# Folding after the first transform stage instead of before it, with eight input and eight staging buffers

### Which function is being tuned?

```python
X = np.fft.fft(x, axis=1)          # x: (2, 3008, 256)
x = np.fft.fft(X, axis=2).real     # then rows flattened: (6016, 256)
h = x @ moe_w_in                   # (256, 2048)
g = np.where(h >= 1, h, np.where(h <= -1, 0.0, (h + 1) ** 2 / 4))
x = g @ moe_w_out                  # (2048, 256)
h = x @ moe2_w_in
return np.maximum(0.01 * h, h) @ moe2_w_out
```

### What does the change do?

The raw x goes to TensorE as it was loaded, with one buffer for each of the eight chunks; the rows of padding are set to zero in those buffers once, by VectorE and GpSimd in turn. The fold and the edge copy are made on z after it is read back, into new tiles `zf`. Batch 0's staging ring has eight buffers instead of four. The order of the transfers in the prologue, and the slots of some operations, move with it. Cut to its core:

```diff
+        zf = [sb(f"zf{q}", [P, 2, D], F32) for q in range(2)]
...
-        x_raw = [sb(f"x_raw{i}", [NB, CH, D], F32, early) for i in range(RING)]
-        x_eo = [sb(f"x_eo{i}", [P, CH, D], F32, early) for i in range(2)]
+        x_raw = [sb(f"x_raw{i}", [P, CH, D], F32, early) for i in range(6)]
         c_raw = sb("c_raw", [P, 2, CW], F32, early)
         wi_raw, wo_raw = sb("wi_raw", [P, 2, FF], F32, early), sb("wo_raw", [P, FB, D], F32, early)
-        x_eo += [sb("x_eo2", [P, CH, D], F32, early)]
-        f_raw = sb("f_raw", [P, P], F32, early)
-        s1 = [sb(f"s1_{i}", [96, 2, 512], F32, early) for i in range(RING)]
-        x_eo += [sb("x_eo3", [P, CH, D], F32, early)]
-        m_row = sb("m_row", [1, 512], F32, early)
+        x_raw += [sb(f"x_raw{i}", [P, CH, D], F32, early) for i in range(6, NCH)]
+        s1 = {0: sb("s1_0", [96, 2, 512], F32, early)}
+        f_raw, m_row = sb("f_raw", [P, P], F32, early), sb("m_row", [1, 512], F32, early)
+        for i in (2, 3, 1, 4, 5, 6, 7):
+            s1[i] = sb(f"s1_{i}", [96, 2, 512], F32, early)
         early.close()
...
-            return c % RING if c < NCH else c % 2
+            return c if c < NCH else c % 2
...
             def load_x(c):
-                bt, i, b = c // NCH, c % NCH, c % RING
-                if c >= RING:
-                    sp.wait_ge(x_even, c - RING + 1)
-                    sp.wait_ge(x_odd, c - RING + 1)
-                    sp.wait_ge(x_edge, c - RING + 1)
+                bt, i, b = c // NCH, c % NCH, c % NCH
+                if bt == 0:
+                    sp.wait_ge(x_pad[b % 2], b // 2 + 1)
+                else:
+                    sp.wait_ge(st1_done, i + 1)
                 for rows in (slice(0, XCUT), slice(XCUT, NB)):
                     sp.dma_start(x_raw[b][rows, :, :], x_v[bt * NB + rows.start:bt * NB + rows.stop,
                                                            i * CH:(i + 1) * CH, :]).then_inc(x_in[b], 16)
...
-            for c in range(RING):
+            for c in range(NCH):
                 load_x(c)
             sp.dma_start(c_raw[:], coltf.rearrange("(k p) c -> p k c", p=P)).then_inc(c_in, 16)
             load_wi(0)
-            for c in range(RING, NCH):
-                load_x(c)
-            load_wo(0)
+            for c in range(4):
+                store_stage1(c)
             load_wi(1)
+            for c in range(4, NCH):
+                store_stage1(c)
             for q in range(2):
                 load_tw(q, q)
-            for c in range(NCH):
-                store_stage1(c)
+            load_wo(0)
             store_m(0)
-            for b in range(RING):
-                sp.wait_ge(s1_out[b], 16 * NCH // RING)
+            for b in range(NCH):
...
             load_wi(2)
             load_wi(3)
-            for c in range(NCH, NCH + 2):
+            load_m(1)
+            load_wo(1)
+            for c in range(NCH, NCH + 4):
                 load_x(c)
-            load_m(1)
-            for t in range(1, QUARTERS):
+            for t in range(2, QUARTERS):
                 load_wo(t)
-            for c in range(NCH + 2, NCH + RING):
+            for c in range(NCH + 4, 2 * NCH):
                 load_x(c)
...
             def slot(g, j, bt):
-                if FOLD_SLOT.get(g - 1, (0, 0))[1] == 1:
-                    store_m(FOLD_SLOT[g - 1][0])
-                c = batch1_chunk(g, 3)
-                if c is not None and c + RING < 2 * NCH:
-                    load_x(c + RING)
-                c = batch1_chunk(g, 4)
+                if FOLD_SLOT.get(g - 2, (0, 0))[1] == 1:
+                    store_m(FOLD_SLOT[g - 2][0])
+                c = batch1_chunk(g, 5)
                 if c is not None:
                     store_stage1(c)
-                if FOLD_SLOT.get(g - 2, (0, 0))[1] == 1:
-                    load_m(FOLD_SLOT[g - 2][0])
+                if FOLD_SLOT.get(g - 3, (0, 0))[1] == 1:
+                    load_m(FOLD_SLOT[g - 3][0])
                 if g in (8, 10):
...
                 q = half_tile(g, 5, 6)
                 if q is not None:
                     m = 2 * (g // FB + 1) + q + 2 * j
+                    sp.wait_ge(z_fold, m - 1)
+                    sp.wait_ge(z_edge, m - 1)
+                    load_z(m, q)
                     sp.wait_ge(st2_done, m - 1)
-                    load_z(m, q)
                     load_tw(m, q)
...
         def _(pool):
-            for b in range(RING):
-                nc.gpsimd.memset(x_eo[b][R1:P, :, :], 0.0).then_inc(x_pad, 1)
+            for b in range(1, NCH, 2):
+                nc.gpsimd.memset(x_raw[b][R1:P, :, :], 0.0).then_inc(x_pad[1], 1)
...
             def stage1(c):
-                pe.wait_ge(x_edge, c + 1)
-                pe.wait_ge(x_even, c + 1)
-                pe.wait_ge(x_odd, c + 1)
+                pe.wait_ge(x_in[c % NCH], 32 * (c // NCH) + 32)
                 if c >= NCH:
                     pe.wait_ge(s1_copied, c)
...
                     last = mm((p_y1 if c < NCH and c % 2 == 0 else p_y2)[a][:], f_raw[:],
-                              x_eo[s1_buf(c)][:, rows, :].rearrange("p n d -> p (n d)"), start=True, stop=True)
+                              x_raw[c % NCH][:, rows, :].rearrange("p n d -> p (n d)"), start=True, stop=True)
...
             def stage2(m, q, tile, first):
                 pe.wait_ge(t_in[q], 16 * (tile + 1))
-                pe.wait_ge(z_in[q], 16 * (tile + 1))
+                pe.wait_ge(z_fold, m + 1)
+                pe.wait_ge(z_edge, m + 1)
...
-                    even, odd, real = z[q][:, bt, 0:P], z[q][:, bt, P:D], tw[q][:, bt, R1:P]
+                    even, odd, real = zf[q][:, bt, 0:P], zf[q][:, bt, P:D], tw[q][:, bt, R1:P]
...
         def _(act):
-            def edge(c):
-                act.wait_ge(x_in[c % RING], 32 * (c // RING) + 32)
-                if c < RING:
-                    act.wait_ge(x_pad, c + 1)
-                else:
-                    act.wait_ge(st1_done, c - 1 if c > NCH else c - RING + 1)
-                nc.scalar.copy(x_eo[s1_buf(c)][0:NB, :, 0:D:P], x_raw[c % RING][:, :, 0:D:P]).then_inc(x_edge, 1)
+            def edge(m, q, tile):
+                act.wait_ge(z_in[q], 16 * (tile + 1))
+                if not (isinstance(tile, int) and tile == 0):
+                    act.wait_ge(st2_done, m - 1)
+                nc.scalar.copy(zf[q][:, :, 0:D:P], z[q][:, :, 0:D:P]).then_inc(z_edge, 1)
...
             def copy_stage1(c):
                 b = s1_buf(c)
                 act.wait_ge(st1_done, c + 1)
-                if s1_before(c) > 0:
+                if c >= NCH:
                     act.wait_ge(s1_out[b], 16 * s1_before(c))
...
-            edge(0)
-            edge(1)
             for c in range(NCH):
-                if c + 2 < NCH:
-                    edge(c + 2)
                 copy_stage1(c)
...
+                if first:
+                    for q in range(2):
+                        edge(q, q, 0)
...
-                if job == 3:
+                if job == 5:
                     for b in range(2):
-                        act.wait_ge(s1_out[b], 16 * (NCH // RING + NCH // 2))
+                        act.wait_ge(s1_out[b], 16 * (1 + NCH // 2))
...
-                if batch1_chunk(g, 3) is not None:
-                    copy_stage1(batch1_chunk(g, 3))
-                if batch1_chunk(g, 2) is not None:
-                    edge(batch1_chunk(g, 2))
-                if g in FOLD_SLOT:
-                    fold_out(*FOLD_SLOT[g])
+                if half_tile(g, 7, 10) is not None:
+                    q = half_tile(g, 7, 10)
+                    edge(2 * (g // FB + 1) + q + 2 * j, q, g // FB + 1 + j)
+                if batch1_chunk(g, 4) is not None:
+                    copy_stage1(batch1_chunk(g, 4))
+                if g - 1 in FOLD_SLOT:
+                    fold_out(*FOLD_SLOT[g - 1])
...
-            def fold_x(c):
-                raw, eo = x_raw[c % RING], x_eo[s1_buf(c)]
-                if c < RING:
-                    dve.wait_ge(x_pad, c + 1)
-                dve.wait_ge(x_in[c % RING], 32 * (c // RING) + 32)
-                if c >= RING:
-                    dve.wait_ge(st1_done, c - 1 if c > NCH else c - RING + 1)
-                nc.vector.tensor_tensor(eo[0:NB, :, 1:P], raw[:, :, 1:P], raw[:, :, D - 1:P:-1],
-                                        ALU.add).then_inc(x_even, 1)
-                nc.vector.tensor_tensor(eo[0:NB, :, P + 1:D], raw[:, :, 1:P], raw[:, :, D - 1:P:-1],
-                                        ALU.subtract).then_inc(x_odd, 1)
+            for b in range(0, NCH, 2):
+                nc.vector.memset(x_raw[b][R1:P, :, :], 0.0).then_inc(x_pad[0], 1)
+
+            def fold_z(m, q, tile):
+                dve.wait_ge(z_in[q], 16 * (tile + 1))
+                if not (isinstance(tile, int) and tile == 0):
+                    dve.wait_ge(st2_done, m - 1)
+                nc.vector.tensor_tensor(zf[q][:, :, 1:P], z[q][:, :, 1:P], z[q][:, :, D - 1:P:-1], ALU.add)
```

(40 more changed lines are left out.)

### What does the profiler show before the change?

One profiled execution on the slowest core, in us unless ns is written; L12 is line 12 of the kernel. 1 busy time (PEld: TensorE's weight loads), 2 busy tenths in 40 slices (PEclk: granted clock), 3 DMA queues, 4 the chain that ended last, 5 costly groups with the idle time before them and its releaser, 6 DMA issues.

```text
span 1056.1 us, 17847 instructions
## 1 busy us (share of the span) xinstructions
PE 1019.5 (97%) x6056; PEld 884.3 (84%) x6056; DVE 778.9 (74%) x1466; ACT 517.2 (49%) x912; POOL 250.2 (24%) x200
## 2 busy tenths in 40 slices
PE   5897799999999999999999999999999999999997
PEld 2465588888888888888888888888888888888897
DVE  3598888877877877877877777777787787787631
ACT  3454555544544544554544544554454454554443
POOL 1000022222222222222222222222222222222243
PEclk9999999999999999999999999999999999999999
DMA  9752230010020020020010010010010010000000
GB/s 273 217 160 65 75 90 21 16 41 1 7 50 0 5 50 0 5 50 0 5 50 0 5 47 0 5 50 0 5 50 0 5 50 0 5 20 1 1 20 19
DMA packets 25100, 38.63 MB, mean 37 GB/s; under 512 B 3327, under 2 KB 16522, under 8 KB 25070
## 3 DMA queue, kind: packets, MB, share of 16 engines
q1 hardware_dynamic: 25070, 38.25, 13.1%
HBM read 25.76 MB, written 12.47 MB: 36 GB/s over the span
## 4 chain that ended last, share of the span: by engine, by line
PE 92%; DVE 3%; issue 2%; ACT 1%; DMA 1%; SPq 0%; ACTq 0%; DVEq 0%
PE p_h L395 24%; PE p_y2a L395 14%; PE p_y2b L395 14%; PE p_eo L395 13%; PE p_y1a L395 12%; PE p_y1b L395 12%; PE p_so L395 1%; PE p_se L395 1%; DMA stage_scratch<-s 1%; DVE x_eo L761 0%; DMA x_raw<-x 0%; DVE h L831 0%; ACT s L622 0%; ACT wo_hi L614 0%; DVE h L851 0%
## 5 line engine op out<-in xcount | busy, mean ns | idle before, releaser
L373 POOL TENSOR_TENSOR g_lo<-g,g_hi 128x512 fp32r<-128x512 f32 (+1 forms) x192 | 246.4, 1283 | 799.0 <-DVE g_lo L808 772.6
L691 ACT ACTIVATE g<-p_h 128x512 f32<-128x512 f32 (+1 forms) x184 | 109.5, 595 | 261.9 <-PE p_h L395 261.9
L827 DVE SCALAR_TENSOR_TENSOR e_full<-xm,w1m,p_eo 128x256 f32<-128x256 f32 x183 | 87.8, 480 | 191.5 <-PE p_eo L395 191.4
L698 ACT CAST g_hi<-g 128x512 fp32r<-128x512 f32 (+1 forms) x192 | 118.6, 618 | 186.3 <-DVE g L814 186.3
L851 DVE SCALAR_TENSOR_TENSOR h<-a,h 128x512 f32<-128x512 f32 x192 | 159.1, 829 | 0.0
L395 PE MATMUL p_h<-y_hi,wi_hi 128*128 128x512 f32 (+1 forms) x368 | 144.6, 393 | 0.8 <-ACT y_hi L723 0.8
L395 PE MATMUL p_h<-y_hi,wi_lo 128*128 128x512 f32 (+1 forms) x368 | 144.2, 392 | 0.0
L395 PE MATMUL p_h<-y_lo,wi_hi 128*128 128x512 f32 (+1 forms) x368 | 142.9, 393 | 0.0
L682 ACT ACTIVATE a<-h,half 128x512 f32<-128x512 f32 x192 | 138.2, 720 | 9.5 <-DVE h L845 9.5
L814 DVE TENSOR_TENSOR g<-p_h,g 128x512 f32<-128x512 f32 (+1 forms) x184 | 125.1, 680 | 17.7 <-ACT g L691 17.7
L831 DVE TENSOR_TENSOR h<-h,a 128x512 f32<-128x512 f32 x192 | 131.3, 684 | 1.5 <-ACT a L682 1.4
(11 more groups left out here) (117 smaller groups left out, 2115.3 us busy)
## 6 DMA issues: line engine op xcount, KB each, us to landing
stage_scratch<-s SPq DMA_DIRECT2D x16, 384.0 KB, 3.1
z<-stage_scratch SPq DMA_DIRECT2D x24, 256.0 KB, 3.6
out<-y_out SPq DMA_DIRECT2D x46, 128.0 KB, 2.3
x_raw<-x SPq DMA_DIRECT2D x16, 320.0 KB
tw<-twid SPq DMA_DIRECT2D x24, 128.0 KB, 3.4
wi_raw<-w_in SPq DMA_DIRECT2D x4, 512.0 KB, 6.9
wo_raw<-w_out SPq DMA_DIRECT2D x4, 512.0 KB, 9.8
wraw<-w_in SPq DMA_DIRECT2D x4, 512.0 KB, 4.3
```

The costliest lines, as they stand in the source:

```text
L373: nc.gpsimd.tensor_tensor(g2_lo[l2 % 2][:, 0:w], g2[l2 % 2][:, 0:w], f32(g2_hi[l2 % 2][:, 0:w]), ALU.subtract).then_inc(g2_lo_done, 1)
L691: nc.scalar.mul(g2[n2 % 2][:, 0:w], h2_bank(n2)[:, 0:w], 0.01).then_inc(leak_done, 1)
L698: nc.scalar.copy(g2_hi[n2 % 2][:, 0:w], g2[n2 % 2][:, 0:w]).then_inc(g2_hi_done, 1)
L827: nc.vector.scalar_tensor_tensor(e_full[n % 2][:], xm[:], w1m[:, f:f + 1], eo_bank(n)[:, 0:PAIRS], ALU.mult, ALU.add).then_inc(e_done, 1)
```

### What were the times without the change?

| what | value |
|---|---|
| median of 3 runs | 1061.66 us (1060.4 to 1061.86) |
| the profiled execution's own time | 1057.88 us |
| its span in the profile | 1056.1 us |
| PE busy | 1019.5 us (97%) |
| DVE busy | 778.9 us (74%) |
| ACT busy | 517.2 us (49%) |
| POOL busy | 250.2 us (24%) |
| DMA moved | 38.63 MB |
| chain that ended last | PE 92%, DVE 3%, issue 2%, ACT 1%, DMA 1% |

### What was expected?

It took VectorE as the limit from 40 to 120 us, TensorE as busy throughout from 140 us. Savings of 1.7 us (prologue) and 6.8 us (early slots) sum to 8.5, taking 1061.7 to 1053 us, range 1047 to 1059.

### What happened to the run time?

Change in run time: -1.6%.

The changed kernel took 1043.64 us (median of 4, 1042.98 to 1044.41) against 1061.6 us: a ratio of 0.9841, 95% interval 0.9829 to 0.9853. In a second set it was 1043.76 against 1059.79 us, ratio 0.9844 (0.9825 to 0.9864). It is faster by 16 to 18 us where 8.5 was forecast, and under the lower end of the forecast range, 1047. Times are compared by their ratio to the kernel before on the same chip where two kernels ran on different chips; 0.001 of it is 1.06 us.

The account below looks back on a forecast made before the run.

Parts of the forecast that it names:

- VectorE's term: From 40 to 120 us: removing x folds frees VectorE 9.6 us; less 1.3 and 1.5, 6.8 us saved.
- a term that the prediction put at nothing without a reason: ScalarE's moved copy of batch-1 stage-one products: the prediction gave it no saving of its own.
- something that might take 1.5 us off the gain: From 40 to 120 us: 1.5 us allowed for chunks where TensorE or ScalarE becomes the limit.
- the forecast of 8.5 us: Whole kernel: 1.7 us saved in the prologue plus 6.8 us from 40 to 120 us.
- The 1.3: From 40 to 120 us: two pairs of z folds put 1.3 us back on VectorE.
- the prologue saves 1.7 us: Prologue: first stage-two product 2.7 us earlier, some 1 us given back, so 1.7 us saved.
- The first step: Prologue: first stage-two product near 35 us instead of 37.7, 2.7 us saved.
- What would be given back: Prologue: some 1 us of the 2.7 lost to four new folds and a colder TensorE.
- the folds of z in the loop cost nothing: From 140 us on: z folds, about 1.4 us per tile of some 80 us, fit VectorE's gaps; nothing gained or lost.
- the way to lose 15 us: Loop: 22 pairs of z folds each holding TensorE 0.7 us would give 1068 us; chance of any slower result 0.06.

### Why the time was missed by half: VectorE's term was about right, ScalarE's copy was not costed

- The main cause of the outcome, and the step that failed, is a term that the prediction put at nothing without a reason. The change moved ScalarE's copy of each batch-1 stage-one product to the slot after the product, and that alone, in the kernel before with its folds kept, gave 8.2 us (1051.15 us, ratio 0.9923). The prediction added up VectorE's busy time and TensorE's waits, and named ScalarE only as something that might take 1.5 us off the gain. Before, ScalarE stood for 22.7 us over eight chunks at that copy, with the high parts of the weight splits queued behind it and VectorE's low parts behind those. With the copy left in its slot but put behind the splits, 7.8 of the 8.2 us came, all of it in the five slots that hold a split; so it is the splits behind the copy that cost, not the copy or its slot. Putting the copy back in the changed kernel cost 9.4 us by the medians and 10.1 by the ratios.
- With the copy put back, the rest of the change is worth 6.5 us (1053.16 us, ratio 0.9939, 95% interval 0.9926 to 0.9953). That is what the forecast of 8.5 us can be held against, since it costed this rest and nothing else. It was somewhat high, and its 1053 us is met only by chance, as that chip ran the kernel before in 1059.88 us and not in 1061.7.
- The prediction said that the folds of x cost VectorE 9.6 us in the early slots, took 1.5 off for chunks where another engine is the limit and 1.3 for folds of z put back there, and so had 6.8 saved. Sixteen operations of that size, which nobody waits for, put into the changed kernel, cost 5.9 us by the medians and 6.7 by the ratios. That is to be compared with 9.6 less 1.5, 8.1 us: the mechanism held, the size was 1.4 to 2.2 us too large. The 1.3 was not measured by itself.
- It said that the prologue saves 1.7 us: stage two 2.7 us earlier, 1 us given back. The first step was right, 35.10 us where 35 was forecast. What would be given back was mis-sized: TensorE had stood for 5.22 us, its granted clock was 0.50 afterwards, and stage two took from 35.10 to 40.6 us where it had taken from 37.66 to 40.6 at 1.00. The first slot started at 43.44 us against 42.98. Over the four traces with the old prologue it started at 42.87 to 44.23 us (mean 43.55), over the five with the new one and its eight buffers at 42.70 to 43.69 (mean 43.19): some 0.4 us saved. With four staging buffers put back it started 2.3 us later, so without the eight buffers the new prologue would by that one trace have been the slower one. The idle time came partly from w_out's first quarter, split ahead of the folds of z, as the prediction had said it would be: with that split moved behind stage two the kernel took 1035.65 us.
- It said that the folds of z in the loop cost nothing, and named their holding TensorE as the way to lose 15 us. They cost nothing: from the start of slot 20 to the end, with 20 of the 22 pairs, the kernel before has 923.3 us (132.82 to 1056.1) and the changed one 922.9 (119.66 to 1042.6), and 922.9 each in a second pair of traces.
- The balance: 8.2 us for the copy and 6.5 for the rest make 14.7 of the 16.5 us that the ratio 0.9844 stands for. The 1.8 us that remain come only with both together, as the copy costs 10.1 us and not 8.2 once the folds are gone. Of the rest, 5.9 to 6.7 us is VectorE's time; TensorE's own waits for the fold (5.0 us over six chunks before) are on top of that or inside it, which no run separates.
- The profiled execution of the kernel before lasted 1057.88 us where the others of its set had 1060.4 or more. Reading the gain from the two spans alone would have given 13.5 us instead of 16 to 18.

### What carries over to other kernels?

When a diff moves an operation from one slot to the next, cost the move like any other edit: ask of the waits of its engine (here ScalarE's, not TensorE's) how long it stands there, and what is queued behind it that the scarce engine needs. Here the operation that waited for a product of the same slot belonged last in its engine's list, or in the next slot. In a stretch where one engine is some 90% busy, price its work by adding copies of it that nobody waits for: here 9.6 us of added VectorE time cost 5.9 to 6.7 us.

### What did the runs show of the hardware?

In the changed kernel TensorE's granted clock was 1.00 up to a standstill of 5.22 us and 0.50 (1.2 of 2.4 GHz) from 33 to 45 us, although TensorE was busy again from 35.10 us (3.00 of 3.00 us from 36 to 39); from 45 to 48 us it was 0.87 on average, and then 1.00. The other five traces with the w_out split ahead of the folds of z, which stood for 4.67 to 6.15 us there, have 0.50 from 36 to 39 us too. After 3.25 us of standstill in front of the same products it was 0.50 in the one trace taken. The five executions of that kernel fall into two groups by mean clock, 0.997 at 1035.6 us and 0.992 to 0.993 at 1039 to 1040 us, and with the gap filled by useless products there were five at 0.996 or 0.997. That the longer group's lower clock arose at this gap is likely, not shown for the executions without a trace; with the gap filled and part of VectorE's work on GpSimd, three of five executions again had 0.995, at 1038.8 to 1039.4 us. The Trainium skill (TensorE: Matmul & The Clock Gate, "What's actually happening") says that the default state is throttled and that activity releases it. These traces agree: 0.50 after the standstill, and 1.00 again once TensorE had been at work for some 10 us.

A GpSimd subtraction that reads two tiles of SBUF (the on-chip memory; PSUM holds TensorE's sums) lengthened a VectorE maximum of two SBUF tiles from 0.68 to 1.92 us, and two VectorE multiplications of two SBUF tiles from 0.68 to 2.46 and 2.48. Each of the three ends 0.55 us after GpSimd's (54.43 and 53.88 us in the first), as if the work had been done only once GpSimd had finished. This agrees with the Trainium skill (SBUF — State Buffer, "Who interferes with whom"), by which a VectorE instruction with two SBUF inputs contends with a GpSimd instruction that reads SBUF, over ports that one of them locks. VectorE operations in between that read one of their inputs from PSUM kept their usual lengths (0.68 and 0.47 us); one of two SBUF inputs, recorded 0.01 us after GpSimd's start, kept its 0.68 us as well, and the order of starts that close is not to be read from GpSimd's rough spans.
